# One unrolled loop on TensorE, earlier state products and a new order of transfers in an attention and MLP kernel

### What is the reference?

```python
f = 1 / (1 + exp(-f_logit))
for t in range(768):                       # batch 4, 8 heads, head_dim 48
    state = f[t] * state + outer(k[t], v[t])
    y[t] = q[t] @ state
x = y as rows                              # 3072 x 384
xn = x / sqrt(mean(x * x) + 1e-6) * rms_g
g = xn @ w_gate                            # 384 x 1536
x2 = (g * sigmoid(g) * (xn @ w_val)) @ w_out
h = x2 @ w_in                              # 384 x 2048
out = where(h >= 1, h, where(h <= -1, 0, (h + 1) ** 2 / 4)) @ w_out2
```

### What was edited?

The loop over the tiles on TensorE is written out; those of the other engines stay. In six blocks, given as (tile, block of the tile), the queries' products with the state are issued two slots ahead of the rest of the block. The values are loaded before the activations are stored and loaded again. At the start one warming pass of TensorE is dropped, and the third slice of the weights is loaded sooner and split later.

```diff
@@ -67,6 +67,7 @@
 WINDOW = 9
 BLOCKS_3 = 12, 20, 27
 BLOCKS_4 = 7, 14, 20, 27
+APART = {(2, 1): 2, (3, 0): 2, (3, 2): 2, (4, 0): 2, (5, 0): 2, (6, 1): 2}
 STAGE, STAGES = 3, 5
 
 
@@ -330,15 +331,16 @@
                         sp.wait_ge(qd_ready, n + c + 1)
                         load_raw(n + c + 1)
                         load_kd(n + c)
+                        sp.wait_ge(y_made, n + c)
+                        load_v(n + c)
                         store_x(n + c - 1)
                         load_x(n + c - 1)
-                        sp.wait_ge(y_made, n + c)
-                        load_v(n + c)
+                    if not last:
+                        sp.wait_ge(y_made, n + chunks)
+                        load_v(n + chunks)
                     store_x(n + chunks - 1)
                     load_x(n + chunks - 1)
                     if not last:
-                        sp.wait_ge(y_made, n + chunks)
-                        load_v(n + chunks)
                         sp.wait_ge(qd_ready, n + chunks + 1)
                         load_raw(n + chunks + 1)
                         store_kd(n + chunks)
@@ -365,9 +367,10 @@
                 sp.wait_ge(y_made, 1)
                 load_v(2)
                 sp.wait_ge(qd_ready, 2)
+                load_wb(2)
                 sp.dma_start(raw_second, qkf[3]).then_inc(raw_second_loaded, 16)
                 sp.wait_ge(y_made, 2)
-                for j in range(2, 8):
+                for j in range(3, 8):
                     load_wb(j)
                 sp.wait_ge(qd_ready, 3)
                 load_raw(4)
@@ -471,10 +474,21 @@
                     pe.sem_inc(score_begun, 1)
                     score(n, c)
 
-                def attend(n, c, scores_next=False):
+                def attend_state(n, c):
+
+                    pe.wait_ge(wide_ready, n + 1)
+                    if n > 0:
+                        pe.wait_ge(xs_ready, n)
+                    for p in range(NP):
+                        for s in range(C // QW):
+                            q = slice(s * QW, (s + 1) * QW)
+                            pe.matmul(y_heads[q, :, p, :], qd[0:PR, half(n, c), p, q],
+                                      wide[0:PR, p, :].rearrange("d (r e) -> d r e", r=2),
+                                      start=(p == 0), stop=False, skip_group_check=True)
+
+                def attend(n, c, scores_next=False, state_done=False):
 
                     pe.wait_ge(scores_ready, n + 1)
-                    pe.wait_ge(wide_ready, n + 1)
                     values, early = v_sb, v_early
                     if isinstance(n, int) and n == 1:
                         pe.wait_ge(v_second_loaded, 32)
@@ -484,22 +498,17 @@
                         pe.wait_ge(v_loaded, 32)
                     else:
                         pe.wait_ge(v_loaded, n * 32)
-                    if not isinstance(n, int) or n > 0:
-                        pe.wait_ge(xs_ready, n)
+                    if n > 0:
                         pe.wait_ge(state_ready, n)
-                    if not isinstance(n, int) or n >= CARRIED:
+                    if n >= CARRIED:
                         pe.wait_ge(kdT_loaded, (n - (CARRIED - 1)) * MOVED)
                     else:
                         pe.wait_ge(kdT_ready, n + 1)
                     if scores_next:
                         pe.wait_ge(qd_ready, n + 2)
                         pe.wait_ge(kd_ready, n + 2)
-                    for p in range(NP):
-                        for s in range(C // QW):
-                            q = slice(s * QW, (s + 1) * QW)
-                            pe.matmul(y_heads[q, :, p, :], qd[0:PR, half(n, c), p, q],
-                                      wide[0:PR, p, :].rearrange("d (r e) -> d r e", r=2),
-                                      start=(p == 0), stop=False, skip_group_check=True)
+                    if not state_done:
+                        attend_state(n, c)
                     for p in range(NP):
                         for b in range(NB):
                             mm = pe.matmul(update_ps[b * BS:(b + 1) * BS, p // 2, p % 2 * D:(p % 2 + 1) * D],
@@ -541,29 +550,23 @@
                         elif o == 14:
                             turn_x(n)
 
+                def attend_tile(i, slot, blocks):
+                    for c, due in enumerate(blocks):
+                        sooner = APART.get((i, c), 0)
+                        if sooner and slot == due - sooner:
+                            attend_state(begin(i) + c, c)
+                        if slot == due:
+                            attend(begin(i) + c, c, scores_next=c + 1 < len(blocks), state_done=sooner > 0)
+
                 def attention_3(i, slot):
-                    n = begin(i)
                     if slot == 5:
-                        score_alone(n, 0)
-                    elif slot == BLOCKS_3[0]:
-                        attend(n, 0, scores_next=True)
-                    elif slot == BLOCKS_3[1]:
-                        attend(n + 1, 1, scores_next=True)
-                    elif slot == BLOCKS_3[2]:
-                        attend(n + 2, 2)
+                        score_alone(begin(i), 0)
+                    attend_tile(i, slot, BLOCKS_3)
 
                 def attention_4(i, slot):
-                    n = begin(i)
                     if slot == 1:
-                        score_alone(n, 0)
-                    elif slot == BLOCKS_4[0]:
-                        attend(n, 0, scores_next=True)
-                    elif slot == BLOCKS_4[1]:
-                        attend(n + 1, 1, scores_next=True)
-                    elif slot == BLOCKS_4[2]:
-                        attend(n + 2, 2, scores_next=True)
-                    elif slot == BLOCKS_4[3]:
-                        attend(n + 3, 3)
+                        score_alone(begin(i), 0)
+                    attend_tile(i, slot, BLOCKS_4)
 
                 def keep_warm(count):
 
@@ -583,7 +586,6 @@
                     turn_kd(1, acc[:, 1, :])
                     score_alone(1, 1)
                     turn_x(0, turned_x[0])
-                    keep_warm(WARM_SCORES)
                     attend(1, 1)
                     keep_warm(WARM_LAST)
                     turn_x(1, turned_x[1])
@@ -710,7 +712,7 @@
                 gated_mlp(0, 1, second_tile)
                 gated_mlp(1, 2, attention_3)
                 gated_mlp(2, 3, attention_4)
-                with pe.Fori(LOOP, TILES - 1) as i:
+                for i in range(LOOP, TILES - 1):
                     gated_mlp(i, i + 1, attention_4)
                 gated_mlp(TILES - 1, None)
                 pe.wait_ge(h_ready, TILES * JB + 1)
@@ -899,7 +901,7 @@
                             sigmoid_gate(i, j)
                         if following is not None:
                             attention(following, 3 * j + 1)
-                            if split and 0 < j <= JB - AHEAD:
+                            if split and j <= JB - AHEAD:
                                 split_wb(j + AHEAD - 1)
                             attention(following, 3 * j + 2)
                         elif j == 1:
@@ -991,7 +993,6 @@
                 square_sum(1)
                 split_wb(1)
                 round_x(0, 1, turned_x[1])
-                split_wb(2)
                 sigmoid_gate(0, 0)
                 gated_mlp(0, 1, split=True, attention=second_tile)
                 gated_mlp(1, 2, attention=attention_3)
```

### What did one profiled run look like?

The page is one execution under the profiler, slowest core; times in us unless marked ns, Lnnn a source line. Parts: engine busy times, 40 slices in busy tenths (PEclk is TensorE's granted clock), DMA queues, the critical chain, the costliest instruction groups (busy, mean ns, idle before and its releaser), DMA issues.

```text
span 961.0 us, 18720 instructions
## 1 busy us (share of the span) xinstructions
PE 930.0 (97%) x7500; PEld 788.0 (82%) x7500; DVE 555.9 (58%) x971; ACT 329.2 (34%) x561; POOL 15.4 (2%) x35
## 2 busy tenths in 40 slices
PE   7999999799999999999999999999999999999998
PEld 4999899698877788787888878888888888888886
DVE  7987657555755574566555554545445455455443
ACT  4653223223322222222233343333333333333333
POOL 1000000000000000000000000000000000000000
PEclk9999999999999999999999999999999999999999
DMA  8622432513332233225122200000000000000000
GB/s 284 253 68 74 128 109 80 164 54 118 96 120 79 68 108 102 89 64 165 50 86 91 91 1 1 1 33 0 0 33 0 1 32 0 33 0 0 33 1 33
DMA packets 52134, 65.90 MB, mean 69 GB/s; under 512 B 14561, under 2 KB 42977, under 8 KB 52065
## 3 DMA queue, kind: packets, MB, share of 16 engines
q1 hardware_dynamic: 51920, 64.75, 21.3%
q10 hardware_dynamic: 144, 0.13, 0.0%
HBM read 51.43 MB, written 13.43 MB: 67 GB/s over the span
## 4 chain that ended last, share of the span: by engine, by line
PE 91%; issue 4%; DMA 3%; SPq 1%; DVE 1%; POOL 0%; ACT 0%; DVEq 0%; POOLq 0%; ACTq 0%
PE gate_ps L597 15%; PE val_ps L597 15%; PE acc L673 13%; PE gate_ps L661 10%; PE val_ps L661 10%; PE acc L619 9%; PE acc L677 7%; PE acc L623 4%; PE pair_ps L459 2%; PE y_ps L500 2%; PE y_ps L516 2%; DMA v_early<-v_dram 1%; DMA x_turn_dram<-x_all 1%; SPq L322 1%; PE pair_ps L505 1%
## 5 line engine op out<-in xcount | busy, mean ns | idle before, releaser
L948 ACT ACTIVATE raw<-raw,columns 128x512 f32<-128x512 f32 x96 | 69.4, 723 | 156.6 <-DVE raw L1391 156.6
L673 PE MATMUL acc<-high 128*128 128x512 f32 x282 | 109.7, 389 | 0.0
L673 PE MATMUL acc<-high,low 128*128 128x512 f32 x282 | 109.7, 389 | 0.0
L619 PE MATMUL acc<-high 128*128 128x512 f32 (+2 forms) x252 | 90.0, 361 | 0.0
L619 PE MATMUL acc<-high,low 128*128 128x512 f32 (+2 forms) x252 | 89.3, 358 | 0.0
L955 ACT ACTIVATE high<-qd 128x512 fp32r<-128x512 f32 x96 | 60.7, 632 | 73.1 <-DVE qd L1396 73.1
L677 PE MATMUL acc<-low,high 128*128 128x512 f32 x282 | 79.2, 389 | 0.0
L1391 DVE TENSOR_SCALAR raw<-val_ps 128x512 f32<-128x512 f32 x48 | 33.2, 691 | 77.5 <-PE val_ps L661 77.5
L1391 DVE TENSOR_SCALAR raw<-gate_ps 128x512 f32<-128x512 f32 x48 | 33.1, 689 | 62.7 <-PE gate_ps L661 62.7
L597 PE MATMUL gate_ps<-high 128*128 (+3 forms) x252 | 66.7, 373 | 2.4 <-DVE h_even L1309 1.5
L1328 DVE TENSOR_TENSOR low<-qd,high 128x512 fp32r<-128x512 f32 x96 | 65.7, 684 | 5.7 <-ACT high L955 5.1
(11 more groups left out here) (142 smaller groups left out, 1703.2 us busy)
## 6 DMA issues: line engine op xcount, KB each, us to landing
raw<-qkf_dram SPq DMA_DIRECT2D x22, 770.0 KB, 4.9
x_all<-wb_dram SPq DMA_DIRECT2D x12, 576.0 KB, 5.5
kd_turn_dram<-after SPq DMA_DIRECT2D x19, 256.0 KB, 3.0
kd<-kd_turn_dram SPq DMA_DIRECT2D x76, 64.0 KB, 2.4
v_sb<-v_dram SPq DMA_DIRECT2D x23, 192.0 KB, 2.5
v_early<-v_dram SPq DMA_DIRECT2D x23, 192.0 KB, 2.6
out_dram<-x_all SPq DMA_DIRECT2D x5, 768.0 KB, 3.8
x_turn_dram<-x_all SPq DMA_DIRECT2D x19, 192.0 KB, 1.9
```

The lines of the kernel that those rows point to most:

```text
L619: pe.matmul(acc[:, m, 0:width(i)], wb_part(w, j, 2, m), h_hi[:, j % 2, 0:width(i)], start=(j == 0 and w is w_hi), stop=False)
L673: pe.matmul(acc[:, m, 0:N2], wc_part(w, j, 1, m), h2_hi[:, j % 2, :], start=(j == 0 and w is w_hi), stop=False)
L948: nc.scalar.activation(act2_buf[:, j % 2, :], act2_buf[:, j % 2, :], ACT.Square, bias=half_col[:, :], scale=0.5).then_inc(square_ready, 1)
```

### What were the times without the change?

| | before |
|---|---|
| time, median of 3 runs | 962.52 us (962.34 to 966.45) |
| profiled execution: its own time | 962.73 us |
| profiled execution: its span | 961.0 us |
| TensorE matmul busy | 930.0 us (97%) |
| VectorE busy | 555.9 us (58%) |
| ScalarE busy | 329.2 us (34%) |
| mean granted TensorE clock | 0.995 |
| chain that ended last | TensorE 91%, issue 4%, DMA 3% |

### Did it help?

The kernel now needs 2.7% less time.

| | before | after |
|---|---|---|
| time, median | 963.31 us (962.34 to 966.45, 4 runs) | 937.95 us (937.48 to 938.00, 4 runs) |
| profiled execution: time, span | 962.73, 961.0 us | 938.00, 936.2 us |
| TensorE matmul busy | 930.0 us | 924.3 us |
| TensorE idle (span less busy) | 31.0 us | 11.9 us |
| mean granted TensorE clock | 0.995 | 1.000 |

The ratio of after to before is 0.973, with a 95% interval of 0.9707 to 0.9754: 25.4 us faster by the medians, 24.8 us between the two profiled spans. Idle time fell by 19.1 us, and busy time by 5.7 us although the same products are made but for the dropped warming pass (0.86 us in two records: 7,498 against 7,500).

The account below looks back on a forecast made before the run. The prediction took TensorE to set the time, busy 930.0 of 961.0 us, with only idle time to win. Its terms, 3.4 + 4.6 + 2 + 3 - 3 = 10 us, took 962.5 to 952.5 us, range 947 to 959 us.

Parts of the forecast that it names:

- the gaps read as late instructions: Four gaps put down to issue ahead of the state products, 112 to 216 us, 6.0 us; splitting bursts should give 3 back.
- the charge: In the code once looped, now straight, bursts of small products may gain gaps of late instructions; 3 us were charged.
- the start: At the start, the dropped warming pass (0.86 us) and the first gate's wait for h_even (1.5 us) should give about 2 us.
- Transfers: Ahead of the state products, TensorE's waits for v_early go, as values load before the activations' store and loads: 3.4 us.
- The loop: On TensorE, two gaps ahead of val_ps, put down to the loop's two jumps back, go when it is written out: 4.6 us.

### Why was the prediction wrong?

The prediction named the right side and was far too small: 10 us, with a time of 952.5 us and a range of 947 to 959 us, against 25.4 us and 937.95 us. The main cause of the outcome is the order of transfers. With that order alone changed, the kernel took 947.69 us against 964.00 us, a ratio of 0.983; with it alone undone in the kernel after, 946.91 us instead of 937.95 us (0.984 and 0.973 of before). The second cause is the loop: with it alone written out, the kernel took 954.44 us against 964.00 us. The two gains, 16.3 and 9.6 us, add up to about the whole.

The sum between the two profiled spans is 24.8 us. Waits for the values make 9.4 us, the gaps at the loop's two jumps 4.6 us, three gaps in straight code 5.1 us (1.55, 0.89 and 2.65), and the start 1.0 us between these two traces; three stretches of products at half clock make about 5.1 us, at 1.7 us each. Together that is 25.2 us, and the blocks whose state products are issued apart where there is no gap to remove give back 1.0 us of it.

Of the 14.6 us between the forecast and the time, about 3 us come from the gaps read as late instructions, 5.1 us each from two terms put at nothing (instructions that were late, and the half clock) and 3 us from the charge; the start and the cost of the early state products take 1.0 us each back.

- **Transfers, 3.4 us forecast, 9.4 us measured.** The mechanism was right and the term too small, since it took only the six gaps that the profile names as waits for v_early, the second transfer of a block's values. Four more, of 1.04 to 1.99 us, stand ahead of the same products and are named issue. With the new order alone all ten were gone. In the trace they could have been told beforehand: the products start 2.74 to 2.84 us after the issue of the transfer, named or not, at eight of the ten.
- **The gaps named issue ahead of the state products, read as late instructions: this is the step that failed.** The prediction wrote of 6.0 us in four gaps that "they stand in bursts of small products, so I read them as instructions that arrive too late", and counted 3 us back. They were waits for the values, and all 6.0 us went with the order of transfers alone. They stand ahead of the burst, at an instruction with waits, not inside it, and no instruction transfer falls into the 5 us ahead of their ends. They also stand at blocks 7, 9, 10 and 11 (counted from 0), while the change issues the state products early in blocks 6, 8 and 10: only one of the four was in a block that it splits. With the old order put back into the kernel after, the gap of one block left its early state products and stood 1.75 us ahead of the first product that reads the values.
- **Instructions that really were late, not counted: 5.1 us.** These are gaps in the middle of products that wait for nothing, in or shortly behind the small products of blocks 6, 8 and 10, the three that the change splits there. Each ends 2.4 to 2.6 us after an instruction transfer. The largest, 2.65 us, was a 16 KB instruction transfer that began only when 770 KB of inputs had nearly passed. When those inputs alone were issued some 5 us later, it was 1.05 us. With the new order alone it was 0.50 us: there the block's products begin at 181.98 us, ahead of the issue of those inputs at 182.64 us, and no longer behind it. The early state products removed the last 2.2 us of such gaps, but were worth only 0.8 us between the profiled spans; in the times, 937.95 us with them and 939.13 us without, the difference is not clear of the noise.
- **The loop, 4.6 us forecast, 8.0 us measured.** With the loop alone written out, the span fell by 8.6 us. The forecast took the gaps but not what follows them: the granted clock fell to 0.50 behind each, and nine products took 3.88 us instead of 2.04. The Trainium skill, in "Runtime: NRT & Kernel Launch", section "Instruction fetch mechanics", says that a taken branch whose target is not in the two pages of instructions that are held forces a fetch of the target before execution goes on. The two gaps of 2.3 us agree: both went with the loop, and each ends 2.8 us after a 16 KB instruction transfer, where the gaps without a jump end 2.4 to 2.7 us after one.
- **The start, 2 us forecast, at most 1.0 us seen.** The warming pass of 0.86 us gave nothing: waits for the scores (0.41 us) and for xs (0.59 us instead of 0.21) took its place, and TensorE was 0.11 us ahead before it and is 0.11 us ahead behind it, at the first gate product (21.82 us instead of 21.93). The second gate of the first tile begins at 24.80 us instead of 25.78, since the wait for h_even fell from 1.5 to 0.6 us. The three kernels with the new start all show 0.6 us there, and three with the old one 1.3 to 1.5 us. But with only the one large transfer issued later, and the start as before, the wait was 0.6 us too, so whether the edit brought it stays open.
- **The charge of 3 us for new gaps in code once looped: 1.5 us with the loop alone, none in the kernel after.** With the loop alone there were two, of 1.19 and 0.32 us. In the kernel after there is none, and with its early state products taken back none either, so it is not these that keep the gaps away.
- **The half clock was in no term.** It makes about 5 us of the result. The profile's mean of 0.995 looked like nothing, but 0.005 of 961 us is 4.8 us. The Trainium skill, in "TensorE: Matmul & The Clock Gate", Part 1, names 1.2 and 2.4 GHz as the clock's two levels; the stretches with 0.50 and 1.00 agree.

### What carries over to other kernels?

A gap named issue ahead of an instruction that has waits may be a transfer: compare the time since the issue of each transfer that it waits for with the same time at gaps where the profile names it. For a gap in the middle of instructions without waits, look for an instruction transfer shortly ahead of its end, here 2.4 to 2.7 us, and at what the other queues moved just before that transfer. Put transfers that something waits for ahead of those with slack, and count for a gap of two microseconds of TensorE the slower products behind it as well.

### What did the runs show of the hardware that was not expected?

- The granted clock fell to half behind gaps of 1.80, 1.98, 2.28, 2.29, 2.38 and 2.65 us, but not behind others of 1.90, 1.99 and 2.38 us. The length of a gap does not settle it, and a kernel with such gaps varies from run to run. In the 21 runs of before beside these experiments the mean clock lay between 0.989 and 0.996, and the time between 957.65 and 966.22 us; all four runs of after had 1.000 and lie within 0.52 us.
- Instruction transfers share the DMA engines with the kernel's own. With those engines 94% busy, a 16 KB instruction transfer came so late that TensorE stood for 2.65 us; with no large transfer ahead of it, the same spot showed 0.50 and 1.05 us.
- Products went on 2.4 to 2.7 us after the start of an instruction transfer at every gap in the middle of products, in five kernels, and 2.8 to 2.9 us after one at the jumps of the loop. In the kernel before, none began in the 5 us ahead of the end of any of the ten waits for the values.
- Issuing a block's state products apart from the rest cost 0.33 to 0.34 us where there was no gap to remove: 1.0 us for three.
